# Gated linear attention and two feed-forward layers: the attention blocks walked in groups of four rows, with merged transfers and regrouped TensorE work

**Trace summary.** The page is one execution under the profiler, slowest core; times in us unless marked ns, Lnnn a source line. Parts: engine busy times, 40 slices in busy tenths (PEclk is TensorE's granted clock), DMA queues, the critical chain, the costliest instruction groups (busy, mean ns, idle before and its releaser), DMA issues.

```text
span 1132.0 us, 24292 instructions
## 1 busy us (share of the span) xinstructions
PE 985.2 (87%) x9864; PEld 952.5 (84%) x9864; DVE 622.2 (55%) x1159; ACT 415.0 (37%) x777; POOL 401.3 (35%) x480
## 2 busy tenths in 40 slices
PE   0044399799799898997999999999999999999998
PEld 0044399799799798897898999999999999999998
DVE  6556378478477576675774337734343443434343
ACT  2012144344345344343444445433333333333332
POOL 5657546356365454564562115401011010101000
PEclk9999999899899899998999999999999999999999
DMA  9455622731632534326314313200000000000000
GB/s 205 115 133 101 156 52 54 155 60 56 130 59 74 116 66 111 88 47 162 57 46 91 59 49 92 91 1 22 1 21 1 22 1 21 22 1 21 1 22 21
DMA packets 164911, 73.75 MB, mean 65 GB/s; under 512 B 133440, under 2 KB 150976, under 8 KB 164800
## 3 DMA queue, kind: packets, MB, share of 16 engines
q1 hardware_dynamic: 158976, 65.02, 24.8%
q10 hardware_dynamic: 5824, 7.18, 2.9%
HBM read 50.33 MB, written 20.64 MB: 63 GB/s over the span
## 4 chain that ended last, share of the span: by engine, by line
PE 71%; SPq 11%; DMA 6%; POOL 4%; issue 3%; DVE 3%; ACT 2%; POOLq 0%; ACTq 0%; DVEq 0%
PE acc_ps L450 11%; PE acc_ps L451 10%; PE acc_ps L452 10%; PE h_ps L452 10%; PE h_ps L450 10%; PE h_ps L451 10%; SPq L243 4%; SPq L191 2%; DMA d_e<-prod 2%; PE at_ps L388 2%; SPq L254 2%; DMA kS<-d_e 2%; PE at_ps L429 2%; PE at_ps L372 2%; PE at_ps L419 2%
## 5 line engine op out<-in xcount | busy, mean ns | idle before, releaser
L723 DVE SCALAR_TENSOR_TENSOR g<-g,h_ps 128x384 f32<-128x384 f32 x256 | 141.7, 553 | 294.5 <-ACT g L597 166.0
L512 ACT ACTIVATE g_hi<-g 128x384 fp32r<-128x384 f32 x256 | 134.4, 525 | 166.6 <-DVE g L723 166.6
L808 POOL TENSOR_TENSOR x_mid<-x_mid,ba 128x96 f32<-128x96 f32 (+10 forms) x88 | 124.8, 1419 | 160.9 <-DVE prod L639 150.6
L592 ACT ACTIVATE g<-h_ps,half_bias 128x384 f32<-128x384 f32 x128 | 74.3, 581 | 224.7 <-PE h_ps L452 221.4
L450 PE MATMUL acc_ps<-g_hi,wb_hi 128*128 128x384 f32 x384 | 142.2, 370 | 0.4 <-DVE x_mid L753 0.4
L597 ACT ACTIVATE g<-h_ps,half_bias 128x384 f32<-128x384 f32 x128 | 74.5, 582 | 178.2 <-PE h_ps L452 178.2
L372 PE MATMUL at_ps<-ident,tm 96*112 96x96 f32 x256 | 34.0, 289 | 119.5 <-DMA tm<-d_k 107.3
L372 PEld LDWEIGHTS at_ps<-ident,tm 96*112 96x112 f32 x256 | 28.4, 159 | 125.0 <-issue 75.4
L451 PE MATMUL acc_ps<-g_lo,wb_hi 128*128 128x384 f32 x384 | 132.1, 344 | 0.0
L452 PE MATMUL acc_ps<-g_hi,wb_lo 128*128 128x384 f32 x384 | 131.9, 343 | 0.0
L450 PE MATMUL acc_ps<-wa_hi,g_hi 128*128 128x384 f32 x384 | 129.1, 336 | 2.1 <-DVE x_mid L753 2.1
(11 more groups left out here) (99 smaller groups left out, 1947.9 us busy)
## 6 DMA issues: line engine op xcount, KB each, us to landing
x_mid<-in_k SPq DMA_DIRECT2D x32, 144.0 KB, 4.0
ba<-in_alpha SPq DMA_DIRECT2D x32, 144.0 KB, 3.6
d_k<-x_mid SPq DMA_DIRECT2D x16, 288.0 KB, 2.5
d_q<-x_mid SPq DMA_DIRECT2D x16, 288.0 KB, 2.5
tm<-d_q SPq DMA_DIRECT2D x64, 72.0 KB, 2.4
tm<-d_k SPq DMA_DIRECT2D x64, 72.0 KB, 2.5
d_e<-prod SPq DMA_DIRECT2D x16, 288.0 KB, 3.6
kS<-d_e SPq DMA_DIRECT2D x64, 72.0 KB, 2.5
```

Source lines behind the costliest of these rows:

```text
L512: return nc.scalar.activation(dst, src, ACT.Copy, **kw)
L592: nc.scalar.activation(g[:, s % 2, :], h_ps[:, s % 2, 0:U], ACT.Relu, bias=half_bias[:, 0:1], scale=0.5).then_inc(s_relu, 1)
L723: nc.vector.scalar_tensor_tensor(g[:, s % 2, :], g[:, s % 2, :], ops[0], h_ps[:, s % 2, 0:U], ops[1], ops[2]).then_inc(s_g, 1)
L808: nc.gpsimd.tensor_tensor(bk[:, :, 0:i, :], bk[:, :, 0:i, :], by, ALU.mult).then_inc(s_kh, 1)
```

**Old kernel.**

| | before |
|---|---|
| time of the profiled execution | 1133.87 us |
| its span | 1132.0 us |
| TensorE matmul busy | 985.2 us (87%) |
| VectorE busy | 622.2 us (55%) |
| ScalarE busy | 415.0 us (37%) |
| GpSimd busy | 401.3 us (35%) |
| L808, GpSimd's decay of the keys | 124.8 us in 88 instructions |
| L372 transposes, TensorE idle before them | 119.5 us |
| chain that ended last: TensorE, DMA issue on SyncE, DMA | 71%, 11%, 6% |

**Task.**

```python
# q, k, v, alpha: [4, 8, 768, 48]
for t in range(768):                                   # state: [4, 8, 48, 48]
    state = alpha[:, :, t, :, None] * state + einsum('bhd,bhe->bhde', k[:, :, t], v[:, :, t])
    y[:, :, t] = einsum('bhd,bhde->bhe', q[:, :, t], state)
x = y.transpose(0, 2, 1, 3).reshape(3072, 384)
h = x @ w_in                                           # [384, 2048]
g = where(h >= 1, h, where(h <= -1, 0, (h + 1) ** 2 / 4))
x = g @ w_out                                          # [2048, 384]
h = x @ w_in2
return (h * clip(h + 3, 0, 6) / 6) @ w_out2            # [3072, 384]
```

**Patch.**

- The block step works on three groups of 4 rows at once for rows 0 to 3 (six groups with both heads of a pair), and then brings the second and the third group in with products over whole groups. GpSimd's keys are decayed in five instructions for a block in place of eleven. `key_ends` moves from GpSimd to VectorE.
- q and k go to one DRAM tensor with padded rows, so that one transfer loads both for a pair (four before); a score tile comes in one transfer (two before) and has two buffers; q, k and alpha are loaded with two transfers each (four before). SyncE issues the transposes' input ahead of the next unit's q and alpha.
- `to_dims` of a pair moves to its own slot 0, 3, 6 or 9; additions and scores of pair n and the two y products of pair n-1 form one burst, and the last pair's y products stand in slot 12.
- The high part of the attention's output is made by ScalarE, not GpSimd. The splitting of some weight groups moves to later slots.

```diff
-ROWS_IN = {0: (0, 1), 1: (2, 3), 2: (4, 5), 4: (6,), 5: (7,), 7: (8,), 8: (9,), 10: (10,), 11: (11,)}
+ORDER = (3, 0, 1, 2)
+SUB = 4
+GROUPS = 2 * ROWS // SUB
+def block_slots(u):
+    first = 0 if u != -1 else 1
+    return {first: (0, 1), 2: (2,), 3 if u != -1 else 4: (3,), 5: (4, 5, 6, 7), 6: (8,), 8: (9,), 9: (10, 11)}
...
-        tm = sb("tm", [P, 2, TILES, 2, HB])
+        tm = sb("tm", [P, TILES, 2, 2, HB])
-        pT = sb("pT", [P, CHUNKS, CHUNK])
+        pT = sb("pT", [P, 2, CHUNKS, CHUNK])
-        d_q = nc.dram_tensor("d_q", [2, PAIRS, U, D], F32, kind="Internal")
-        d_k = nc.dram_tensor("d_k", [2, PAIRS, U, D], F32, kind="Internal")
+        d_qk = nc.dram_tensor("d_qk", [PAIRS, U, 2, 2, HB], F32, kind="Internal")
-        d_p = nc.dram_tensor("d_p", [2, CHUNK, PAIRS, CHUNKS, CHUNK], F32, kind="Internal")
+        d_p = nc.dram_tensor("d_p", [R, PAIRS, CHUNKS, CHUNK], F32, kind="Internal")
...
+        W_SPLIT = {(-2, 11): 0, (-2, 12): 1, (-2, 13): 2, (-1, 13): 3, (-1, 14): 4, (0, 5): 5, (0, 8): 6, (0, 11): 7}
+        def raw(eng, t, dram, b, signal):
+            for h in range(2):
+                src = dram[b // HALVES, h:NH:2, (b % HALVES) * U:(b % HALVES + 1) * U, :].rearrange(
+                    "p (b r) d -> p b (r d)", r=ROWS)
+                dst = t[:, h].rearrange("p r d -> p (r d)")
+                eng.dma_start(dst, src).then_inc(signal, 16)
...
+            def write_rows(b, t, tensor, signal):
+                for h in range(2):
+                    dst = d_qk[:, :, tensor, h, 0:D].rearrange("p (b r) d -> (p b) r d", r=ROWS)
+                    sp.dma_start(dst, t[:, h]).then_inc(signal, 16)
...
-                for t, dram in ((0, d_q), (1, d_k)):
-                    for h in range(2):
-                        sp.dma_start(tm[0:TOK, t, :, h, 0:D], dram[h, p].rearrange("(t k) d -> k t d", k=TOK)).then_inc(
-                            s_tm, 16)
+                sp.dma_start(tm[0:TOK].rearrange("p t x h d -> p t (x h d)"),
+                             d_qk[p].rearrange("(t k) x h d -> k t (x h d)", k=TOK)).then_inc(s_tm, 16)
...
                 if unit_ok(b):
                     n = PAIRS * b
-                    if b:
-                        load_v(n)
+                    write_q(b)
                     write_k(b)
-                    write_q(b)
                     write_S(b)
+                    load_tm(n)
                     if unit_ok(b + 1):
                         raw_a(b + 1)
-                    if b:
-                        load_v(n + 1)
-                    load_tm(n)
-                    if unit_ok(b + 1):
                         raw_q(b + 1)
                     write_e(b)
...
+            def products(n, k):
+                additions(n)
+                pe.wait_ge(s_kT, n + 1)
+                pe.wait_ge(s_kd, n + 1)
+                pe.wait_ge(s_q24, n + 1)
+                for c in range(CHUNKS):
+                    near_scores(n, c)
+                for c in range(CHUNKS):
+                    last = far_scores(n, c)
+                last.then_inc(s_score, 1)
+                if k:
+                    inter_ready(n - 1)
+                    for c in range(CHUNKS):
+                        inter(n - 1, c)
+                    intra(n - 1)
             def attention(u, s):
                 a, b = u + 1, u + 2
                 n = PAIRS * a + s // 3
                 if unit_ok(a) and s < 12:
                     if s % 3 == 0:
-                        additions(n)
+                        to_dims(n)
                     if s % 3 == 1:
-                        scores(n)
-                        inter(n)
-                    if s % 3 == 2:
-                        if s < 11:
-                            to_dims(n + 1)
-                        intra(n)
-                if unit_ok(b) and s == 15:
-                    to_dims(PAIRS * b)
+                        products(n, s // 3)
+                if unit_ok(a) and s == 12:
+                    ...
+                    intra(n)
+                if unit_ok(b) and s == 13:
+                    block_decays(b)
...
-                each = bq[:, :, i:i + 1, :].to_broadcast([P, 2, i + 1, D])
-                nc.vector.tensor_tensor(prod[:, :, 0:i + 1, :], bk[:, :, 0:i + 1, :], each, ALU.mult).then_inc(s_prod, 1)
+                if i < SUB:
+                    keys, each = bk6[:, :, 0:i + 1, :], bq6[:, :, i:i + 1, :].to_broadcast([P, GROUPS, i + 1, D])
+                    of, sums = prod6[:, :, 0:i + 1, :], sS6[:, :, i:i + ROWS * i + 1:ROWS]
+                else:
+                    j = i // SUB * SUB
+                    keys, each = bk[:, :, 0:j, :], bq[:, :, i:i + 1, :].to_broadcast([P, 2, j, D])
+                    of, sums = prod[:, :, 0:j, :], sSh[:, :, i:i + ROWS * (j - 1) + 1:ROWS]
+                nc.vector.tensor_tensor(of, keys, each, ALU.mult).then_inc(s_prod, 1)
                 dve.wait_ge(s_prod, ROWS * b + i + 1)
...
-                nc.vector.reduce_sum(sS[:, :, 0:i + 1, i], prod[:, :, 0:i + 1, :], axis=AX.X).then_inc(s_red, 1)
+                nc.vector.reduce_sum(sums, of, axis=AX.X).then_inc(s_red, 1)
...
-                by = ba[:, :, i:i + 1, :].to_broadcast([P, 2, i, D])
-                nc.gpsimd.tensor_tensor(bk[:, :, 0:i, :], bk[:, :, 0:i, :], by, ALU.mult).then_inc(s_kh, 1)
+                by = ba6[:, :, i:i + 1, :].to_broadcast([P, GROUPS, i, D])
+                nc.gpsimd.tensor_tensor(bk6[:, :, 0:i, :], bk6[:, :, 0:i, :], by, ALU.mult).then_inc(s_kh, 1)
...
+            def over_second(b):
+                ...
+                by = ba[:, :, 7:8, :].to_broadcast([P, 2, SUB, D])
+                nc.gpsimd.tensor_tensor(bk[:, :, 0:4, :], bk[:, :, 0:4, :], by, ALU.mult).then_inc(s_kh, 1)
+                ...
+                nc.gpsimd.tensor_tensor(bq[:, :, 4:8, :], bq[:, :, 4:8, :], by, ALU.mult).then_inc(s_qt, 1)
+            def over_third(b):
+                ...
+                by = ba[:, :, 11:12, :].to_broadcast([P, 2, 2 * SUB, D])
+                nc.gpsimd.tensor_tensor(bk[:, :, 0:8, :], bk[:, :, 0:8, :], by, ALU.mult).then_inc(s_kh, 1)
+                ...
+                nc.gpsimd.tensor_tensor(bq[:, :, 8:12, :], bq[:, :, 8:12, :], by, ALU.mult).then_inc(s_qt, 1)
```

More of the change, by code:

```diff
@@ L177, in staged_count, with rows_of @@
             return sum(STAGED_BYTES[i] for i in range(j + 1) if i % STAGES == j % STAGES)
-        W_LOAD = {(-2, 0): (0, 1, 2), (-2, 6): (3,), (-2, 9): (4,), (-2, 12): (5,), (-1, 5): (6,), (-1, 8): (7,)}
-        W_SPLIT = {(-2, 3): 0, (-2, 5): 1, (-2, 8): 2, (-1, 2): 3, (-1, 4): 4, (-1, 7): 5, (-1, 9): 6, (-1, 11): 7}
+        W_SPLIT = {(-2, 11): 0, (-2, 12): 1, (-2, 13): 2, (-1, 13): 3, (-1, 14): 4, (0, 5): 5, (0, 8): 6, (0, 11): 7}
+        def rows_of(src, first, step, n):
+            if first + KM * step <= DM:
+                return src[first:first + KM * step].rearrange("(c r) n -> r c n", c=KM)[0:n]
+            back = first + KM * step - DM
+            return src[first - back:DM].rearrange("(c r) n -> r c n", c=KM)[back:back + n]
@@ new lines, in load_w @@
+        def load_w(eng, j):
+            f0, signal = (j // 2) * FGROUP, s_wraw[j % STAGES]
+            if j >= STAGES:
+                eng.wait_ge(s_w, j - STAGES + 1)
+            if j % 2 == 0:
+                dst = staged_group(j).rearrange("p (c n) -> p c n", c=KM)
+                cols = slice(f0 * P, (f0 + FGROUP) * P)
+                for r0, r1, first, step in ((0, 48, 0, 96), (48, 64, 288, 32), (64, 112, 48, 96), (112, 128, 304, 32)):
+                    eng.dma_start(dst[r0:r1], rows_of(w_in1[:, cols], first, step, r1 - r0)).then_inc(signal, 16)
+            else:
+                eng.dma_start(staged_group(j).rearrange("p (f n) -> p f n", f=FGROUP),
+                              w_out1[f0 * P:(f0 + FGROUP) * P, :].rearrange("(f p) n -> p f n", p=P)).then_inc(signal, 16)
@@ L266, in load_v @@
             def load_v(n):
-                a, p, slot = n // PAIRS, n % PAIRS, n % 2
+                a, p, slot = n // PAIRS, ORDER[n % PAIRS], n % 2
                 if n >= 2:
@@ L324, in unit @@
                         raw_k(b + 1)
+                    if b:
+                        load_v(n)
                     load_kS(n)
+                    load_S(n)
+                    if b:
+                        load_v(n + 1)
+                    load_S(n + 1)
+                for j in {-2: (3, 4, 5), -1: (6, 7)}.get(u, ()):
+                    load_w(sp, j)
             def load_swap(j):
@@ L346, in _ @@
             sp.wait_ge(s_pzero, 1)
-            for h, (r0, r1) in enumerate(TROWS):
-                for p in range(PAIRS):
-                    sp.dma_start(d_p[h, :, p], pT[r0:r1]).then_inc(s_dzero, 16)
+            for p in range(PAIRS):
+                sp.dma_start(d_p[:, p], pT[0:R, 0]).then_inc(s_dzero, 16)
+            sp.wait_ge(s_xzero, 1)
+            sp.dma_start(d_qk[:, :, :, :, D:HB].rearrange("p (b r) x h d -> (p b) (r x h) d", r=ROWS),
```

(122 more changed lines are left out.)

287 lines of the change are left out of this document (145 added, 142 removed).

**Outcome.** The kernel now needs 8.9% more time.

The changed kernel takes 1235.21 us (median of four runs, 1234.16 to 1236.11) against 1134.35 us for the kernel before: a ratio of 1.0887, 95% interval 1.0866 to 1.0909. It is 101 us slower, where 1057 us had been forecast.

The account below looks back on a forecast made before the run. TensorE was taken to bound the kernel from about 136 us on, a chain of dependent steps the opening before that. Shared rounds 45 us and opening 33 us off 1135 us gave 1057 us, range 1030 to 1092.

Parts of the forecast that it names:

- The prediction's other side: Longer burst and VectorE's slots 5 and 6 delay joins; opening gains nothing; about 1145 us; chance of slower 0.03.
- 34 us of waits: Shared rounds: transposes' DRAM input, 29.3 us over six rounds, and additions, 5.0 us; expected gone.
- The 5 us for fewer bursts: Shared rounds of attention and first feed-forward layer: fewer TensorE bursts give perhaps 5 us.
- the only bound of a round, 71 us of work: Shared rounds: TensorE bounds the kernel; a round of 79.0 us before, 71 us expected.
- The clock: Shared rounds: clock 0.96 against 1.00 in second layer; mostly returns without the gap, 2 us in each of six rounds, 12 us.
- Its fear, four rows in one slot holding TensorE up: Shared rounds: VectorE, 55 us of work plus key_ends, must fit 71 us with four rows in slot 5; 6 us given back.
- 33 us were forecast: Opening, before about 136 us: 8 us off the first block step and about 25 us off what follows.
- The first block step: Opening: GpSimd's key work falls from 66 rows to 30, VectorE's stays; 34.4 us to 26 us, 8 us off.
- The rest: Opening, first block step's end to first feed-forward slot: fewer SyncE transfers, earlier transposes' input, shorter second step; about 25 us off.
- 78 had been forecast: Whole kernel: 45 us off the shared rounds and 33 us off the opening, from 1135 us.

**Why the prediction was wrong.**

**The main cause.** The change merges the loads of q, k and alpha into two transfers each, and the DRAM side of each has an outermost dimension of 4 (the pairs). While such transfers run, the mean busy share of the 16 DMA engines stands at about 0.2, that of four engines, in most slices of 15 us at the end of a round; alpha's first load takes 24.65 us and not 7.71, and the load of k ends some 15 us after its issue in each round. What is queued behind them, above all the decayed keys for the first pair's state additions, comes late: TensorE waits 98.6 us for these keys (5.0 us before). With nothing changed but the order of the two outer dimensions, so that the outermost is 32, the kernel took 1130.7 us and not 1235.2 (a control of time only, since the blocks then land on other partitions than the later steps expect); with the old four transfers and the right result 1148.4 us; and the merge alone, put into the kernel before, cost that one 113 us. The Trainium skill, "DMA: Bandwidth & Descriptors", section "Rules for kernel authors", warns of exactly this: an outermost dimension of a size under 16 confines a transfer to at most that many engines. The share of 0.2, which rose to 0.8 and 0.9 with 32 outermost, agrees.

**The step that failed.** The prediction counted the merged transfers only on SyncE, as fewer issues in the opening, and took their duration for unchanged. It looked at the number of transfers and not at their shape. The whole of the 101 us is this step: with 32 outermost the kernel ties with the one before (ratio 0.9977). Of the 178 us between the forecast and the measured time it is 104.5; the other 74 us are forecast gains that did not come, and the parts below tell of them. The prediction's other side, about 1145 us with TensorE idle over 11 us in each round, named the longer burst and VectorE's slots. TensorE was idle 111.8 us in seven rounds, 16 us in each, but for another reason.

**The transposes' waits.** It said that 34 us of waits, for the transposes' input and for kS, would go. With q, k and alpha loaded in four transfers each, as before, and all else as in the change (called the four-transfer form here), the first kind did go (47.0 to 2.9 us; 17.7 of the 47.0 were a single wait that the forecast had left out), the second grew, from 5.0 to 18.6 us, and 29.0 us of waits for the levels came up, which are GpSimd's products of the transposed keys and queries with their decay factors, needed by the scores. That was the overlooked second part: the change packs the transposes, ScalarE's copies and the levels into one slot's distance ahead of the scores, and in GpSimd's order the levels stand behind decays that wait for VectorE's rows. With the levels put first, and two rows of the block step moved with them, these waits fell to 2.9 us and the kernel took 1112.6 us and not 1148.4. The 5 us for fewer bursts were not isolated: a third burst made the kernel 27 us slower, but moved other work with it.

**The loop of a round.** The prediction took TensorE for the only bound of a round, 71 us of work. In the four-transfer form a round takes about 81.5 us, with TensorE busy for 73.9. The chain of waits shows a second path: the last decay, SyncE's issues of q, k, scores, the transposes' input, alpha, q, key ends and k (18.7 us in one round), 5 to 7 us until k has landed, row 0, and what stands behind it. Writing q and k in padded rows of 192-byte runs lengthens it (the four issues took 5.45 us against 1.96 in whole rows), and the eight transfers of the scores stand in it for 5.7 us. Whole rows again took 25 us off the four-transfer form, the scores behind all but kS 24 us, each alone. Both gains support the path, but whole rows shortened SyncE's stretch by about 1 us and the round by 4, so what bounds a round is only in part shown.

**The clock.** It expected the granted clock to rise from 0.96 toward 1.00 in the shared part, for 12 us. The mechanism was right and its condition wrong: as long as there were waits in each round the clock fell, to 0.89 in the changed kernel and 0.93 in the four-transfer form (0.97 over the same part before), and the same matmuls were busy 15 us longer. In the fastest version (four transfers, q and k in whole rows, GpSimd's levels ahead of the decays, the scores last on SyncE) it reached 0.99 and the busy time of the shared part fell to 532.3 from 549.7 us, 17 us.

**VectorE.** Its fear, four rows in one slot holding TensorE up, did not come true: with four transfers and the rows in the change's slots no such wait of 0.4 us or more stands in the rounds, and in the fastest version, which has the same four rows in slot 5 but the next one a slot later, TensorE waits 4.2 us in six times for the low parts that VectorE makes.

**The opening.** 33 us were forecast. It took 149.2 us in the changed kernel, 123.6 us in the four-transfer form and 116.8 us in the fastest version, against 136.0: 13 us lost, 12 and 19 us won. The first block step was to shrink from 34.4 to 26 us and took 29.4 in the four-transfer form (12.06 to 41.48). The rest was to lose 25 us of nearly 90 and took 82.1 us there, 7 us less. That it is a chain through each pair's steps, which the change shortens little, was read from the chain of waits and not tried.

**What the plan was worth.** In the fastest version the same groups of rows and the same two bursts take 1082.0 us, 52 us off where 78 had been forecast. Putting SyncE's issues in this order gave the old kernel 13 us, so at least the larger part needs the new structure or GpSimd's order; the two were not separated.

**What to carry to other kernels.**

When transfers are merged, look at the outermost dimension of both sides before counting issues saved: a leading 4 cost this kernel 104 us, and swapping two dimensions gave them back, at the price that the blocks land on other partitions and the later steps must follow. When the profile shows TensorE waiting for a transfer, look at the DMA share during the wait: here a flat 0.2, where the other order of dimensions showed 0.8 and 0.9, told of few engines and not of much data. And before forecasting that a round shrinks to its busiest engine, follow the loop through the issuing queue and the in-order engines once around.

**What the runs showed of the hardware.**

Writes of 192-byte runs held the issuing queue longer than writes of the same bytes in 2304-byte runs: over five rounds four of 288 KB took 4.2 to 5.5 us to issue against 1.9 to 3.6, and the median write 4.2 against 2.8 us to land.

A wait on TensorE cost more than itself here. After 12.0 us idle for kS at 350 to 365 us, the changed kernel's TensorE worked at a granted clock of 0.50, the lower level of 1.2 GHz:

```profile
368.00:373.00 5.00, 5.00 (x74) 4.95 (x71) 4.18 (x12) 0.52 (x1) 2.92 (x3) 0.50 0.07 14
```

The chain of waits shows matmuls 0.32 us apart until 374 us, and 0.17 us apart a little later. Putting GpSimd's levels first took 26 us of waits and 19.6 us of busy time away, at a clock of 0.96 and not 0.93. The Trainium skill, "TensorE: Matmul & The Clock Gate", section "Part 1: The HAM clock gate (the "warmup" mystery)", describes a gate that halves the clock when TensorE has been idle; this row, 0.50 after the idle time, agrees.
